# Experts of a mixture: gathered quarter rows, turns in 32x32 squares on VectorE, products in halves, one loop per expert

## The diff under test

- The rows of x are gathered per tile in four quarters, so that partition 32q+r holds quarter q of slot r's row; the index of the quarter is worked out on TensorE and VectorE (`gidx`), and four buffers are filled in turn by GpSimd, in the same loop in which it scatters results.
- VectorE copies the tile's rows out of the buffer and turns them in 32x32 squares, and turns the relu values likewise; TensorE has no transposes in this stage. The expert weights are loaded in another order of rows (four groups of 32 rows per chunk), so that the products match.
- Each product is done in two halves, with relu and turn for each half. The second product belongs to the same tile, not to the one before.
- TensorE has one loop per expert in place of a first tile and a loop for the others, and signals `expert_done` after the expert's last tile.
- The split of w_in and w_out: half of w_in and all of w_out get their high part from ScalarE, and more of the low parts are made inside the dense layer.

```diff
-EARLY = 5
-SPLIT = {5: 5, 7: 6, 8: 7}
+WIN_SLOT = 3
+WIN_LOW = {2: 5, 3: 6, 5: 7}
+WOUT_HIGH = {2: 2, 4: 3, 6: 4, 8: 5, 10: 6, 11: 7}
+WOUT_LOW = {4: 2, 6: 3, 8: 4, 10: 5, 11: 6, 13: 7}
...
-        xg = at("x_sorted", b, [P, NBLK, DM])
+        xg = at("x_sorted", b, [P, CG, P])
+        x_now = at("x_one_tile", b + 2 * KB, [P, P])
         c = b + 37 * KB + 512
-        xblk = at("x_one_block", c, [P, DM])
-        xTt = at("xT_tile", c + 2 * KB, [P, KC, MT])
-        hid = at("hidden", c + 2 * KB + 512, [P, FG])
-        hT = at("hidden_T", c + 3 * KB + 512, [P, JC, P])
+        xTt = at("xT_tile", c, [P, KC, MT])
+        hid = [at(f"hidden{u}", c + (1 + u) * KB // 2, [P, P]) for u in range(2)]
+        hT = [at(f"hidden_T{u}", c + (3 + u) * KB // 2, [P, KC, MT]) for u in range(2)]
         y_out = at("y_out", c + 4 * KB + 512, [P, CG, P])
...
-                sp.dma_start(wslot[s][:, c, :], weights[NCH * src + c, :, :]).then_inc(w_loaded[s][c % FLIGHT], 16)
+                rows = weights[NCH * src + c, :, :]
+                if src < E:
+                    first, part = NCH * src + KC * (c // KC), MT * (c % KC)
+                    rows = weights[first:first + KC, part:part + MT, :]
+                sp.dma_start(wslot[s][:, c, :], rows).then_inc(w_loaded[s][c % FLIGHT], 16)
...
-            pool.wait_ge(idx_ready, 1)
-            for k in range(NBLK + 3):
-                if k < NBLK:
-                    pool.indirect_dma_start(xg[:, k, :], None, xd,
-                                            bass.IndirectOffsetOnAxis(ap=idx[:, k:k + 1].bitcast(U32), axis=0))\
-                        .then_inc(gathered[k % 4], 16)
-                if k >= 3:
-                    pool.wait_ge(gathered[(k - 3) % 4], 16 * ((k - 3) // 4 + 1))
-                    pool.sem_inc(blocks_ready, 1)
+            pool.wait_ge(gidx_ready, 1)
+            xq = xd.rearrange("t (q f) -> (t q) f", q=CG)
+            for j in range(CG):
+                pool.indirect_dma_start(xg[:, j, :], None, xq,
+                                        bass.IndirectOffsetOnAxis(ap=gidx[:, 0, j:j + 1].bitcast(U32), axis=0))\
+                    .then_inc(gathered[j], 16)
+            for j in range(2):
+                pool.wait_ge(gathered[j], 16)
+                pool.sem_inc(x_ready, 1)
...
-            def scatter_block(k):
+            def block_of_tiles(k):
                 for j in range(CG):
+                    pool.wait_ge(xt_ready, CG * k + (j + 1))
+                    g.tensor_copy(gidx_now[:, j:j + 1], gidx[:, bass.ds(k + 1, 1), j:j + 1].rearrange("p o q -> p (o q)"))\
+                        .then_inc(gidx_copied, 1)
+                    pool.wait_ge(gidx_copied, CG * k + (j + 1))
+                    pool.sem_inc(gidx_taken, 1)
+                    pool.indirect_dma_start(xg[:, j, :], None, xq,
+                                            bass.IndirectOffsetOnAxis(ap=gidx_now[:, j:j + 1].bitcast(U32), axis=0))\
+                        .then_inc(gathered[j], 16)
+                    pool.wait_ge(gathered[(j + 2) % CG], 16 * (k + (1 if j < 2 else 2)))
+                    pool.sem_inc(x_ready, 1)
                     ge(pool, y_stored[j], 16 * k)
                     g.tensor_copy(idx_now[:, j:j + 1], idx4[:, bass.ds(k, 1), j:j + 1].rearrange("p o q -> p (o q)"))\
                         .then_inc(idx_copied, 1)
@@ -547,11 +570,12 @@
                     pool.indirect_dma_start(yd, bass.IndirectOffsetOnAxis(ap=idx_now[:, j:j + 1].bitcast(U32), axis=0),
...
+            def relu(n, u):
+                act.wait_ge(h_ready[u], n + 1)
+                sc.activation(hid[u][:, :], h_ps[u][:, 0:P], ACT.Relu).then_inc(relu_done[u], 1)
...
-            copy_xT(0)
-            copy_block(1)
-            relu(0)
-            copy_xT(1)
-            copy_hT(0)
+            for u in range(2):
+                relu(0, u)
             with act.Fori(1, ntiles) as n:
-                copy_block(n + 1)
-                relu(n)
-                copy_xT(n + 1)
+                relu(n, 0)
                 copy_y(n)
-                copy_hT(n)
+                relu(n, 1)
             copy_y(ntiles)
             primed(act, y_copied, ntiles)
             act.sem_inc(y_copied, CG - 1)
+            def win_high(c):
+                chunk_wait(act, WIN_SLOT, 1, c)
+                sc.activation(win_hi[:, c, :], wslot[WIN_SLOT][:, c, :], ACT.Copy).then_inc(win_hi_act, 1)
+            def wout_high(c):
+                chunk_wait(act, 0, 2, c)
+                sc.activation(wout_hi[:, c, :], wslot[0][:, c, :], ACT.Copy).then_inc(wout_hi_done, 1)
+            act.wait_ge(expert_done, 7)
+            for c in range(KC, NCH):
+                win_high(c)
             act.wait_ge(gate_ready, 1)
...
+            dve.wait_ge(gidx_spread, 1)
+            v.tensor_scalar(gidx[:, 0:NBLK, :], gidx_ps[:, 0:CG * NBLK].rearrange("p (q k) -> p k q", q=CG), float(CG),
+                            group_col[:, :], ALU.mult, ALU.add).then_inc(gidx_ready, 1)
...
+            def take_x(n):
+                dve.wait_ge(x_ready, n + 1)
+                v.tensor_copy(x_now[:, :], xg[:, bass.ds(n % CG, 1), :].rearrange("p o f -> p (o f)")).then_inc(x_taken, 1)
+            def turn_x(n):
+                dve.wait_ge(x_taken, n)
+                v.transpose(xTt[:, :, :].rearrange("p c q -> p (c q)"), x_now[:, :]).then_inc(xt_ready, 1)
+            def turn_hidden(n, u):
+                dve.wait_ge(relu_done[u], n + 1)
+                v.transpose(hT[u][:, :, :].rearrange("p c q -> p (c q)"), hid[u][:, :]).then_inc(ht_ready[u], 1)
+            dve.wait_ge(base_ready, 1)
+            last_tile = dve.value_load(base[0:1, E:E + 1], min_val=E, max_val=MAXT) - 1
+            dve.wait_ge(x_ready, 1)
+            v.transpose(xTt[:, :, :].rearrange("p c q -> p (c q)"), xg[:, 0, :]).then_inc(xt_ready, 1)
+            with dve.Fori(0, last_tile) as n:
+                turn_hidden(n, 0)
+                take_x(n + 1)
+                turn_hidden(n, 1)
+                turn_x(n + 1)
+            turn_hidden(last_tile, 0)
+            turn_hidden(last_tile, 1)
+            dve.sem_inc(xt_ready, CG - 1)
+            def win_low(c, sem, count):
+                dve.wait_ge(sem, count)
+                v.tensor_tensor(win_lo[:, c, :], wslot[WIN_SLOT][:, c, :], win_hi[:, c, :].bitcast(F32), ALU.subtract)\
                     .then_inc(win_lo_done, 1)
...
             dve.wait_ge(expert_done, 7)
-            for c in range(EARLY):
-                wout_split(c)
+            for c in range(KC):
+                chunk_wait(dve, WIN_SLOT, 1, c)
+                v.tensor_copy(win_hi[:, c, :], wslot[WIN_SLOT][:, c, :]).then_inc(win_hi_done, 1)
...
-                    if g == 0 and f in SPLIT:
-                        wout_split(SPLIT[f])
+                    if g == 0 and f in WIN_LOW:
+                        win_low(WIN_LOW[f], win_hi_act, WIN_LOW[f] - KC + 1)
+                    if g == 0 and f in WOUT_LOW:
+                        wout_low(WOUT_LOW[f])
...
+            pe.wait_ge(idx_ready, 1)
+            for q in range(CG):
+                last = te.matmul(gidx_ps[:, NBLK * q:NBLK * (q + 1)], spread4[:, q, :], idx[:, :], start=True, stop=True)
+            last.then_inc(gidx_spread, 1)
...
-            def first_product(n, e):
-                primed(pe, xt_ready, n + 1)
-                primed(pe, relu_done, n)
+            def first_product(n, e, u):
+                if u == 0:
+                    pe.wait_ge(xt_ready, n + 1)
                 w = wslot[SLOT_OF[e]]
                 for c in range(KC):
                     for g in range(CG):
-                        last = te.matmul(h_ps[MT * g:MT * (g + 1), 0:FG], xTt[:, c, :], w[:, c, FG * g:FG * (g + 1)],
+                        o = FG * g + P * u
+                        last = te.matmul(h_ps[u][MT * g:MT * (g + 1), 0:P], xTt[:, c, :], w[:, c, o:o + P],
                                          start=(c == 0), stop=(c == KC - 1))
-                last.then_inc(h_ready, 1)
-            def second_product(n, e):
-                primed(pe, ht_ready, n)
-                primed(pe, y_copied, n - 1)
+                last.then_inc(h_ready[u], 1)
+            def second_product(n, e, u):
+                pe.wait_ge(ht_ready[u], n + 1)
+                if u == 0:
+                    primed(pe, y_copied, n)
                 w = wslot[SLOT_OF[e]]
-                for k in range(CG * JC):
+                for c in range(KC):
                     for g in range(CG):
-                        o = DM * (k % 2) + P * g
-                        last = te.matmul(y_ps[MT * g:MT * (g + 1), 0:P], hT[:, k % JC, MT * (k // JC):MT * (k // JC + 1)],
-                                         w[:, KC + k // 2, o:o + P], start=(k == 0), stop=(k == CG * JC - 1))
-                last.then_inc(y_ready, 1)
+                        o = DM * u + P * g
+                        last = te.matmul(y_ps[MT * g:MT * (g + 1), 0:P], hT[u][:, c, :], w[:, KC + c, o:o + P],
```

(89 more changed lines are left out.)

## The program it belongs to

```python
def _moe_ref(x, w_skip, w_gate, w1, w2):       # w1 (8, 512, 1024), w2 (8, 1024, 512)
    do_compute = x @ w_skip > 0
    out = x.copy()
    xc = x[do_compute]
    logits = xc @ w_gate
    e_idx = np.argmax(logits, axis=1)
    ...                                        # gate_w: the softmax value of the chosen expert
    for e in range(E):
        mask = e_idx == e
        h = np.maximum(xc[mask] @ w1[e], 0.0)
        y[mask] = gate_w[mask, None] * (h @ w2[e])
    out[do_compute] = xc + y

def _moe2_ref(x, w_in, w_out):                 # w_in (512, 2048), w_out (2048, 512)
    h = x @ w_in
    return (h * np.cos(h)) @ w_out
```

## The kernel as it stood

| what | before |
|---|---|
| time, median of 3 runs | 520.44 us (519.46 to 521.01) |
| the profiled execution: its own time | 521.56 us |
| the profiled execution: span of the trace | 519.8 us |
| TensorE busy | 458.9 us (88%) |
| VectorE busy | 289.8 us (56%) |
| ScalarE busy | 211.7 us (41%) |
| GpSimd busy | 79.5 us (15%) |
| data moved by DMA | 77.36 MB |

### Its profile

The page is one execution under the profiler, slowest core; times in us unless marked ns, Lnnn a source line. Parts: engine busy times, 40 slices in busy tenths (PEclk is TensorE's granted clock), DMA queues, the critical chain, the costliest instruction groups (busy, mean ns, idle before and its releaser), DMA issues.

```text
span 519.8 us, 10988 instructions
## 1 busy us (share of the span) xinstructions
PE 458.9 (88%) x4241; PEld 363.7 (70%) x4241; DVE 289.8 (56%) x706; ACT 211.7 (41%) x450; POOL 79.5 (15%) x161
## 2 busy tenths in 40 slices
PE   0788999358899969695999999999999999999996
PEld 0566777354567646494778888888888888888884
DVE  2798685500000005564488877576677677665664
ACT  0467657102333423202354444444544544444443
POOL 5455321035142213140000000000000000000000
PEclk9999789568999988987999999999999999999999
DMA  9979879999999689817000000033000002000002
GB/s 220 229 234 242 276 212 361 386 396 365 313 378 404 251 279 380 301 63 243 3 0 0 2 0 2 0 122 121 1 0 2 1 1 81 1 0 0 1 0 82
DMA packets 36143, 77.36 MB, mean 149 GB/s; under 512 B 4416, under 2 KB 15680, under 8 KB 36096
## 3 DMA queue, kind: packets, MB, share of 16 engines
q1 hardware_dynamic: 32800, 69.89, 40.4%
q0 software_dynamic: 1760, 4.98, 3.0%
q10 hardware_dynamic: 1536, 1.84, 1.1%
HBM read 65.95 MB, written 10.75 MB: 148 GB/s over the span
## 4 chain that ended last, share of the span: by engine, by line
PE 49%; DVE 2%; issue 1%; DMA 1%; ACT 1%; POOL 1%; POOLq 0%; ACTq 0%; DVEq 0%
PE bank L1137 16%; PE bank L1138 16%; PE bank L1139 16%; PE bank L1237 1%; DMA y_stage<-y_tokens 1%; DVE reduced L969 1%; DVE reduced L972 1%; POOL y_tokens L547 1%; DMA y_tokens<-y_out,row_of_slot_now 0%; ACT h_copy L691 0%; ACT turns L688 0%; DVE reduced L975 0%; DVE x_tile L946 0%; DVE gT_lo L984 0%; POOL row_of_slot_now L540 0%
## 5 line engine op out<-in xcount | busy, mean ns | idle before, releaser
L1137 PE MATMUL bank<-x2T,win_hi 128*128 128x512 f32 x192 | 76.4, 398 | 1.4 <-DVE x2T L952 1.4
L1137 PE MATMUL bank<-wout_hi,gT_hi 128*128 128x512 f32 x192 | 75.0, 391 | 2.9 <-DVE gT_lo L984 2.9
L1138 PE MATMUL bank<-x2T,win_hi 128*128 128x512 f32 x192 | 75.5, 393 | 0.0
L1139 PE MATMUL bank<-x2T,win_lo 128*128 128x512 f32 x192 | 75.4, 393 | 0.0
L1139 PE MATMUL bank<-wout_hi,gT_lo 128*128 128x512 f32 x192 | 74.8, 389 | 0.0
L1138 PE MATMUL bank<-wout_lo,gT_hi 128*128 128x512 f32 x192 | 74.8, 389 | 0.0
L695 ACT ACTIVATE turns<-reduced,half_pi 128x512 f32<-128x512 f32 x48 | 34.8, 724 | 73.9 <-DVE reduced L975 73.9
L688 ACT ACTIVATE turns<-bank,quarter 128x512 f32<-128x512 f32 x48 | 33.0, 688 | 71.1 <-PE bank L1139 71.1
L914 DVE CAST win_hi<-w_slot 128x1024 fp32r<-128x1024 f32 x8 | 5.5, 692 | 94.7 <-PE bank L1202 94.2
L965 DVE TENSOR_SCALAR turns<-turns 128x512 f32<-128x512 f32 x48 | 20.5, 426 | 60.4 <-ACT turns L688 60.4
L567 ACT ACTIVATE prob<-neg_scores,neg_max 128x120 f32<-128x120 f32 x96 | 30.0, 384 | 38.3 <-DVE neg_max L761 38.3
(11 more groups left out here) (152 smaller groups left out, 683.9 us busy)
## 6 DMA issues: line engine op xcount, KB each, us to landing
w_slot<-weights SPq DMA_DIRECT2D x80, 512.0 KB, 7.1
k_padded<-k_T SPq DMA_DIRECT2D x8, 384.0 KB, 6.1
v_tok<-v_pairs SPq DMA_DIRECT2D x8, 384.0 KB, 8.4
v_window<-v_pairs SPq DMA_DIRECT2D x8, 384.0 KB, 4.6
y_tokens<-zeros SPq DMA_DIRECT2D x6, 512.0 KB, 7.7
x_tile<-x_plain SPq DMA_DIRECT2D x12, 256.0 KB, 4.5
out<-out_stage SPq DMA_DIRECT2D x12, 256.0 KB, 2.1
q<-q_T SPq DMA_DIRECT2D x7, 384.0 KB, 7.3
```

What stands on the lines that cost most here:

```text
L1137: te.matmul(out_ap, a[0], b[0], start=start, stop=False)
L1138: te.matmul(out_ap, a[0], b[1], start=False, stop=False)
L1139: return te.matmul(out_ap, a[1], b[0], start=False, stop=stop)
```

## A guess before measuring

It took dense TensorE work (experts 1 and 2), then weight transfers waiting for TensorE, as alternating limits of the expert stage. Stage -25 and splits +2 gave -23 us, late fetches perhaps 3 more: 495 us, 484 to 508.

## Timing with the edit

Run time went up by 39.9%.

The kernel after took 728.18 us against 519.95 us on the same chips, a ratio of 1.399 (95% interval 1.391 to 1.407). Three of its four executions lay between 725.63 and 728.53 us, the fourth took 1786.44 us, which no trace explains. Times in this document are medians of all executions of a version, while ratios and their intervals leave out executions in a slower state of the chip and that fourth one. The profiled execution took 727.84 us, its span is 725.2 us.

What follows compares the result with a forecast made beforehand.

Steps and rivals of the forecast that it cites:

- follow their weights: End of the expert stage: single tiles finish as their weights arrive, so eighteen tiles end near 200 instead of 225.
- The rival that it named: Expert stage: GpSimd needs over 6.5 us per tile, stage ends after 231, about 527 us; slower had chance 0.04.
- A tile was to cost: Expert stage: without transposes about 3.9 us of products, 4.0 to 4.4 us per tile on either engine, from 4.70.
- The stage was to end near 200: Expert stage: eighteen tiles end near 200 instead of 225, counted as -25 us in the sum.
- 5 us for the tiles: Expert stage: twelve tiles save 0.4 us each, 5 us in all.
- 4.7 us for the signal: Expert stage: the signal for a slot no longer waits for the next expert's tile, another 4.7 us saved.
- The passage to the dense layer: From last expert signal to dense layer: 20.4 us before, may shrink little, since returns of y meet loads of w_out.
- Moved splits: Dense layer: splits moved there cost VectorE some slots, an estimated 2 us.
- The sum, -23 to -26: Whole kernel: -25 for the stage and +2 for splits give -23; late fetches may give 3 more.
- Late fetches: TensorE's instruction fetches: with half the code, they may give 3 us more.

Runs made afterwards that it cites:

- the change with plain rows: The kernel after, but the host reorders the expert weights so that each load takes 128 rows in a row, as before the change: 494.26 us, ratio 0.952.

## Looking back

### Why the prediction was wrong: the form of a load, not the work

The prediction was 495 us (484 to 508) with 0.94 for faster; measured were 728.18 us.

**The main cause.** The change loads each 512 KB chunk of expert weights as four groups of 32 rows, with 4 as the first dimension of the source pattern, and such a load moves some 104 GB/s at a DMA share of 0.26, where whole rows give 407 GB/s at 1.03 (all traffic of that window). The 64 expert chunks are 33.6 MB: 320 us at 105 GB/s, 82 us at 407. In the kernel after, the weight queue ran at that low rate without a pause from about 80 to about 400 us. Put alone into the kernel before, this form took 734.91 us; the change with plain rows took 494.26 us. It is the number of entries in the first dimension and not the place of the rows in DRAM: the same rows with 32 outside took 494.6 us, nearly adjoining rows with 4 outside 761.79 us, and with 8 outside the share was 0.55 and the time of that execution 568.69 us.

The Trainium skill, DMA: Bandwidth & Descriptors, section on why a DMA increments its semaphore by 16, states that a transfer uses the largest number of engines, up to 16, that divides the slowest dimension of both patterns. By that rule 4, 8, 32 and 128 rows outside use 4, 8, 16 and 16 engines, and the trace agrees: shares of 0.26, 0.55, 1.02 and 1.03. The same page's table of latencies and other facts warns of slow copies at row pitches of large powers of two. This was not the cause here: with groups of rows at the same 512 KB spacing but 32 outside the loads were fast, and with nearly adjoining rows and 4 outside they were slow.

**The step that failed.** The prediction let the single tiles at the end "follow their weights" and so finish near 200 us. That took the rate of the weight queue from before (some 405 GB/s), although the diff changes the statement that issues the loads; the sum has no term for it, and the loads ran at 104 GB/s, which put the last signal at 423.01 us. The rival that it named, a GpSimd loop of over 6.5 us per tile, was not the one: where TensorE had its weights, GpSimd's scatters came 4.13 us apart (179.74 to 183.87), as estimated (4.0 to 4.4).

**Two effects of the same cause, hidden behind it.** The store of x was issued behind slow chunks, so that the first gather waited 64.57 us for it (8.55 us with whole rows) and the first product came 54.8 us late. And behind waits for weights of up to 19.93 us the granted clock was at its lower level (0.50), so that a product took 3.64 in place of 1.95 us. Both lie beside a weight queue without a pause, so that by these traces they add little to the 205 us that the span grew (519.8 to 725.2).

**The other steps,** read on the version with plain rows (profiled span 493.2 us against 519.8 before):
- A tile was to cost about 3.9 us of products, and 4.0 to 4.4 us with GpSimd: measured 3.76 us, against 4.70, until TensorE ran into GpSimd's 4.07 us per tile; the tiles from 144.09 us on came 3.9 to 4.2 us apart.
- The stage was to end near 200: the last signal came at 192.53, 32.7 us before the 225.26 of the kernel before. The 25 us forecast for it was not added up from terms: 5 us for the tiles and 4.7 us for the signal were named.
- The passage to the dense layer was to stay near 20.4 us: it grew to 26.6 (192.53 to 219.15), as GpSimd, with a gather and a scatter per tile and gathers for a block that doesn't come, was still scattering. Without those gathers the kernel took 490.89 us against 495.39 on the same chip, likely a gain of 3 to 4 us (ratios 0.942 and 0.949, whose intervals overlap). GpSimd's scatters also came up to 5.9 us apart, in place of 4.07, while VectorE split weights.
- Moved splits were to cost 2 us: the dense layer took 274.1 us against 274.2. Nothing.
- The sum, -23 to -26, met the -26.6 of the traces (-32.7 for the stage, +6.2 for the passage), but by another route than it was argued, and so by luck. Late fetches were given 3 us as an extra, and the form of the code was the largest term: with all of the change but two copies of the tile's code per expert, the kernel took 526.18 us, 32 us more than with one copy, and no less than before (1.017). With the signal one tile late as well it took 517.31 us (0.999). So in either form with two copies, all the rest of the change brought no gain that can be measured. The 32 us are breaks of up to 4.57 us, 21.5 us in all in place of 5.0, and 12.2 us more of TensorE's own time, mostly products at the low clock behind them. That these breaks are late fetches of code is argued from the packets for instructions, which fell from 36 to 27, and from the edit, which changes TensorE's code alone. With the weight loads moved away, the breaks behind 187 us were 6.5 us in place of 9.3; how much is due to the jumps and how much to the traffic was not settled.

The Trainium skill, Runtime: NRT & Kernel Launch, section Instruction fetch mechanics, says that code comes in blocks of 16 KiB by DMA and that a taken branch out of the window of blocks held stops the engine until its target has come. The trace agrees in the size (0.44 MB in 27 packets is 16 KB each), and the breaks lie near the change from one expert's code to the next (4.43 and 4.57 us in an expert's first product); that a jump left the blocks held there, no run shows.

### What to carry to other kernels

When a diff touches the access pattern of a transfer, price the transfer anew, even if bytes, row length and count are the same: look at its first dimension, and let the host or a rearranged pattern put many entries outside (32 and 128 were fast here, 4 and 8 slow). A DMA share that sits at 0.26 or 0.55 while engines wait for data was the mark of it here, where a queue that was really full showed 1.02. Look at it first, since such a queue hides everything else: the tile was faster in the slow kernel too. And where a loop body is written out twice for the sake of a first iteration, count its code: one copy per expert was worth 32 us here, and 23 us against the version with two copies and a late signal.

### What the hardware showed that was not expected

- The rate of a load followed the first dimension of its source pattern: 104, 212, 384 and 407 GB/s for 4, 8, 32 and 128.
- With two copies of the code, TensorE stood still within a product for up to 4.57 us, and for 2.26 us even with the DMA queue nearly empty (31 GB/s).
- GpSimd needed 4.07 to 4.13 us for a gather and a scatter, slower than the 3.76 us of TensorE's tile. The backlog shows in short waits of TensorE for results to be copied out (0.29 and 0.51 us at 150 and 154 us) and in full when the stage ends.
- Beside VectorE's splits GpSimd's small index copy took 1.03 us in place of 0.20, and an indirect transfer 1.80 us in place of 0.99; the same is seen in the kernel before (1.05 and 0.19 us, 1.61 and 0.98).
